# Moving two thirds of a block attention into the first feed-forward network's steps

**Trace summary.** How to read it: one execution, slowest core, us unless ns; L and a number is a source line. 1 busy time by engine, 2 the same in 40 slices (tenths; PEclk the granted TensorE clock), 3 DMA queues, 4 the chain that set the end, 5 groups by cost and what they waited for, 6 DMA issues and landing times.

```text
span 661.6 us, 8788 instructions
## 1 busy us (share of the span) xinstructions
PE 622.7 (94%) x3000; PEld 489.5 (74%) x3000; DVE 507.5 (77%) x945; ACT 289.5 (44%) x617; POOL 299.3 (45%) x384
## 2 busy tenths in 40 slices
PE   5798889999997999999999949999999999999996
PEld 1556667777785888888888838888888888888884
DVE  2857886888888777788888687777777777777774
ACT  1756874233334333343332452444454444544442
POOL 3946675999222222256999933222222222222220
PEclk9987999999998999999999988999999999999998
DMA  7878661332000000012233210000010000100001
GB/s 277 242 206 249 191 215 33 97 92 68 0 1 0 1 1 0 1 32 81 80 96 95 60 36 1 0 2 0 1 64 0 1 0 2 64 0 1 0 1 64
DMA packets 31436, 38.97 MB, mean 59 GB/s; under 512 B 2400, under 2 KB 18784, under 8 KB 31392
## 3 DMA queue, kind: packets, MB, share of 16 engines
q1 hardware_dynamic: 31392, 38.41, 18.9%
HBM read 34.08 MB, written 3.15 MB: 56 GB/s over the span
## 4 chain that ended last, share of the span: by engine, by line
PE 30%; DVE 26%; issue 23%; ACT 9%; POOL 6%; DMA 4%; SPq 1%; POOLq 0%; ACTq 0%; DVEq 0%
PE ps L499 12%; POOL g_lo L380 6%; DVE tmp_b L725 6%; DVE tmp_a L721 5%; PE ps L458 4%; PE ps L460 4%; PE ps L459 4%; DVE tmp_b L723 4%; ACT tmp_b L601 4%; DVE g_raw L709 4%; DVE tmp_b L727 3%; ACT tmp_b L599 3%; DMA q_t<-q_t_dram 3%; PE ps L414 2%; PE ps L400 2%
## 5 line engine op out<-in xcount | busy, mean ns | idle before, releaser
L380 POOL TENSOR_TENSOR g_lo<-g_raw,g_hi 128x512 fp32r<-128x512 f32 x95 | 126.4, 1330 | 303.6 <-ACT g_hi L576 261.7
L458 PE MATMUL ps<-x_hi,win_hi 128*128 128x512 f32 x384 | 150.9, 393 | 0.0
L459 PE MATMUL ps<-x_lo,win_hi 128*128 128x512 f32 x384 | 150.6, 392 | 0.0
L460 PE MATMUL ps<-x_hi,win_lo 128*128 128x512 f32 x384 | 150.5, 392 | 0.0
L615 ACT ACTIVATE tmp_a<-tmp_b,bias_two 128x512 f32<-128x512 f32 x48 | 34.8, 725 | 145.6 <-DVE tmp_b L754 145.6
L739 DVE TENSOR_SCALAR tmp_b<-tmp_b 128x512 f32<-128x512 f32 x48 | 51.4, 1070 | 59.0 <-ACT tmp_b L611 59.0
L599 ACT ACTIVATE tmp_b<-tmp_b 128x512 f32<-128x512 f32 x48 | 30.4, 633 | 127.8 <-DVE tmp_b L727 127.8
L499 PE MATMUL ps<-wout_hi,g_hi 128*128 128x512 f32 x188 | 75.9, 404 | 10.9 <-DVE x_lo L701 8.4
L458 PEld LDWEIGHTS ps<-x_hi,win_hi 128*128 128x128 f32 x384 | 72.2, 188 | 16.5
L459 PEld LDWEIGHTS ps<-x_lo,win_hi 128*128 128x128 f32 x384 | 72.1, 188 | 16.1
L460 PEld LDWEIGHTS ps<-x_hi,win_lo 128*128 128x128 f32 x384 | 72.1, 188 | 16.1
(11 more groups left out here) (69 smaller groups left out, 1045.2 us busy)
## 6 DMA issues: line engine op xcount, KB each, us to landing
stage_in<-w_in_dram SPq DMA_DIRECT2D x32, 256.0 KB, 2.6
stage_out<-w_out_dram SPq DMA_DIRECT2D x32, 256.0 KB, 2.7
q_t<-q_t_dram SPq DMA_DIRECT2D x12, 512.0 KB, 4.2
v_win<-v_dram SPq DMA_DIRECT2D x24, 192.0 KB
k_t<-k_t_dram SPq DMA_DIRECT2D x8, 384.0 KB, 6.3
v_rows<-v_dram SPq DMA_DIRECT2D x12, 256.0 KB, 6.7
out_dram<-stage_out SPq DMA_DIRECT2D x6, 256.0 KB, 2.0
out_dram<-stage_in SPq DMA_DIRECT2D x6, 256.0 KB, 2.4
```

The lines of the kernel that those rows point to most:

```text
L380: nc.gpsimd.tensor_tensor(g_lo[m % 3][:], g_raw[m % 2][:], g_hi[m % 3][:].bitcast(F32), ALU.subtract).then_inc(g_lo_done, 1)
L458: nc.tensor.matmul(dst, win_hi[c][:, k, :], x_hi[t][:, k, :], start=(k == 0), stop=False)
L459: nc.tensor.matmul(dst, win_hi[c][:, k, :], x_lo[t][:, k, :], start=False, stop=False)
L460: last = nc.tensor.matmul(dst, win_lo[c][:, k, :], x_hi[t][:, k, :], start=False, stop=(k == KD - 1))
```

**Timings so far.**

| what | value |
|---|---|
| time, median of 3 runs | 663.62 us (663.36 to 673.01) |
| the profiled execution's own time | 663.29 us |
| its span in the profile | 661.6 us |
| PE (TensorE matmul) busy | 622.7 us, 94% |
| DVE (VectorE) busy | 507.5 us, 77% |
| ACT (ScalarE) busy | 289.5 us, 44% |
| POOL (GpSimd) busy | 299.3 us, 45% |
| mean ns of the FFN1 operations on DVE, one tile each: L715, L721, L723, L725, L727, L709 (in 140 to 390 us) | 682, 771, 688, 1277, 570, 684 |
| mean ns on ACT: Abs L599, Sin L601, g_hi copy L576, a table load | 633, 725, 622, 1283 |
| mean ns of the attention on DVE (0 to 120 us): mask L650 with its accumulator read, L657, L661, L665 | 269 + 82, 304, 158, 520 |
| mean ns of the attention on ACT: exponential L535 with its accumulator read, copy L543 | 389 + 188, 372 |
| mean ns on POOL: g_lo L380 | 1330 |

**Computes.**

```python
# attention, per head: a band of 31 keys around the query, and 24 block sums
k_sum = k.reshape(B, H, nb, block, D).max(axis=3)      # block = 32, nb = 24
v_sum = v.reshape(B, H, nb, block, D).mean(axis=3)
mask_l = np.abs(pos[:, None] - pos[None, :]) < window  # window = 16
scores_l = np.where(mask_l, scale * q @ k.T, -1e9)
scores_s = scale * q @ k_sum.T + np.log(block)
a = softmax(concatenate([scores_l, scores_s]))
x = a @ concatenate([v, v_sum])
# feed-forward 1, then feed-forward 2
h = x @ w_in;  g = h * np.cos(h);                      x = g @ w_out
h = x @ w_in2; g = h * np.tanh(np.log1p(np.exp(h)));   out = g @ w_out2
```

**Patch.** The work of attention is cut in pairs of units: four query blocks of one pair of heads. The 8 pairs of token tile 0 are done first, by themselves; the 16 pairs of tiles 1 and 2 are done inside FFN1's first 32 steps, one pair per two steps. In these steps h has two PSUM banks in place of four, since attention takes banks 6 and 7. ScalarE changes its function table twice per two steps (Exp, Sin). The second product of FFN1 runs two steps behind (`LAG1`), that of FFN2 three (`LAG2`), and at each new token tile one first product is done ahead of a second product. Weights are loaded straight to where their low part will be, and split there: the staging buffers are gone; ScalarE, not GpSimd, copies the high part of `w_in`. The number of turns is rounded by a conversion to int32, so one VectorE pass goes, and the quarter turn is folded in, so Abs goes. Queries, key windows and value windows are laid out per pair by the host, and loaded per pair.

```diff
...
+def plan(pairs):
+    out = []
+    for j in range(pairs):
+        t, r = j // 8, j % 8
+        p, half = (r % 4, r // 4) if t == 1 else (r // 2, r % 2)
+        group = 2 * t + half
+        out.append((t, p, half, group // 3, NB * group % 12))
+    return out
...
+        win_hi, win_lo, win_raw, wout_hi, wout_lo, wout_raw, chunk_at = [], [], [], [], [], [], []
+        for c in range(C):
+            chunk_at.append(top[0])
+            win_hi.append(place(f"win_hi{c}", [P, KD, P], F32R)[0])
+            lo, at = place(f"win_lo{c}", [P, KD, P], F32R)
+            win_lo.append(lo)
+            win_raw.append(place(f"win_raw{c}", [P, KD, P], at=at)[0])
+            wout_hi.append(place(f"wout_hi{c}", [P, DM], F32R)[0])
+            lo, at = place(f"wout_lo{c}", [P, DM], F32R)
+            wout_lo.append(lo)
+            wout_raw.append(place(f"wout_raw{c}", [P, DM], at=at)[0])
...
+        turns, turns_at = place("turns", [P, T], I32)
+        arg, g1_lo, arg_at = [], [], []
+        for i in range(3):
+            a, at = place(f"arg{i}", [P, T])
+            arg.append(a)
+            arg_at.append(at)
+            g1_lo.append(place(f"g1_lo{i}", [P, T], F32R, at=at)[0])
+        g1_hi, g1_hi_at = [], []
+        for i in range(2):
...
+        def s_bank(j):
+            bank = 0 if j < FIRST and j % 2 else 6
+            return ps[:, bank, 0:KEYS].rearrange("r (i k) -> r i k", i=NB)
+        def pt_bank(j):
+            bank = 1 if j < FIRST and j % 2 else 7
+            return ps[0:KC, bank, :]
+        def o_bank(j):
+            bank = 2 + j % 2 if j < FIRST else 6
+            return ps[:, bank, 0:NB * QB]
...
+        def h_bank(n):
+            return ps[:, 4 + (n % 2 if n < MIX else n % 4), 0:T]
...
+        def tile_ends(n, lag):
+            return n >= lag and (n - lag) % C == C - 1
+        def opens_tile(n):
+            return n >= C and n % C == 0 and n < 2 * STEPS
...
+            def load_keys_q(j):
+                if j >= FIRST + 2:
+                    sp.wait_ge(scores_mm, j - 1)
+                sp.dma_start(keys_ring[j % 2][:, :, 0:WIN], kw[j - FIRST].rearrange("r (i k) -> r i k", i=NB)).then_inc(kq_in[j % 2], 16)
+                sp.dma_start(q_ring[j % 2][:].rearrange("r i h s -> r (i h s)"), q[j]).then_inc(kq_in[j % 2], 16)
+            def load_v(j):
+                if j >= FIRST + 2:
+                    sp.wait_ge(o_mm, j - 1)
+                sp.dma_start(v_ring[j % 2][0:WIN, :, :].rearrange("r i d -> r (i d)"), vw[j]).then_inc(vw_in[j % 2], 16)
+                p, b = PAIR[j][1], PAIR[j][3]
+                sp.wait_ge(vsum_sb, b + 1)
+                sp.dma_start(v_ring[j % 2][WIN:KC, :, :], vsum_part(b, p, NB)).then_inc(vw_in[j % 2], 16)
+            def load_w_in(m):
+                c = m % C
+                if m >= C:
+                    sp.wait_ge(h_mm, STEPS - 2 * C + m + 1)
+                sp.dma_start(win_raw[c][:].rearrange("r k f -> r (k f)"), (w_in1, w_in2)[m // C][c]).then_inc(win_in[c], 16)
+            def load_w_out(m):
+                c = m % C
+                if m >= C:
+                    sp.wait_ge(y_mm, 4 * (STEPS - 2 * C + m + 1))
+                sp.dma_start(wout_raw[c][:], (w_out1, w_out2)[m // C][c]).then_inc(wout_in[c], 16)
...
+            for p in range(NP):
                 load_k(0, p)
-            load_q(1)
-            load_v_win(0)
+                load_q(2 * p)
+                load_q(2 * p + 1)
             load_w(0)
-            load_v_win(1)
-            load_q(2)
-            load_v_rows(1, range(0, 2))
             load_w(1)
-            for g in range(2, NG):
-                load_v_win(g)
-                if g + 1 < NG:
-                    load_q(g + 1)
-                if g in (2, 3):
-                    load_v_rows(1, range(2 * (g - 1), 2 * g))
-                if g == GB - 2:
...
-                    load_w_in(n)
-                if n - LAG - 1 >= C:
-                    load_w_out(n - LAG - 1)
+            sp.wait_ge(vsum_sb, 1)
+            for p in range(NP):
+                sp.dma_start(v_early[WIN:KC, 2 * p:2 * p + 2].rearrange("r j i d -> r (j i) d"),
+                             vsum_part(0, p, 2 * NB)).then_inc(vsum_in[p], 16)
+            for j in (FIRST, FIRST + 1):
+                load_keys_q(j)
+                load_v(j)
+                load_w(j - FIRST + 2)
+            for p in range(NP):
+                load_k(1, p)
+            v_rows_load(sp, 1)
+            for c in range(4, FIRST):
+                load_w(c)
+            sp.wait_ge(o_mm, FIRST)
+            load_w(8)
+            load_w(9)
+            for j in range(FIRST + 2, PAIRS):
+                load_keys_q(j)
+                if j == FIRST + 2:
+                    load_w(10)
+                    load_w(11)
+                if j == FIRST + 3:
+                    load_w(12)
+                    load_w(13)
+                if j == FIRST + 4:
+                    sp.wait_ge(ksum_done, B * NP)
...
+            def add_maxima(j):
+                t, p, half, b, block0 = PAIR[j]
+                if j >= FIRST:
+                    pool.wait_ge(ksum_done, b * NP + p + 1)
+                if j >= FIRST + 2:
+                    pool.wait_ge(scores_mm, j - 1)
+                nc.gpsimd.tensor_scalar(keys_tile(j)[:, :, WIN:KC], ksum[:, b, p, :].unsqueeze(1).broadcast_to([P, NB, NS]),
                                         1.0, 0.0, ALU.mult, ALU.add).then_inc(keys_ready, 1)
+            def split_in(m):
+                c = m % C
+                pool.wait_ge(win_hi_done, m + 1)
+                nc.gpsimd.tensor_tensor(win_lo[c][:], win_raw[c][:], win_hi[c][:].bitcast(F32),
+                                        ALU.subtract).then_inc(win_split, 1)
+            def split_out(m):
+                c = m % C
+                pool.wait_ge(wout_in[c], 16 * (m // C + 1))
+                nc.gpsimd.tensor_scalar(wout_hi[c][:], wout_raw[c][:], 1.0, 0.0, ALU.mult, ALU.add).then_inc(wout_hi_done, 1)
+                pool.wait_ge(wout_hi_done, m + 1)
+                nc.gpsimd.tensor_tensor(wout_lo[c][:], wout_raw[c][:], wout_hi[c][:].bitcast(F32),
+                                        ALU.subtract).then_inc(wout_split, 1)
+            def g_lo_part(n):
+                pool.wait_ge(g_hi_done, n + 1)
+                if n < STEPS:
+                    nc.gpsimd.tensor_tensor(g1_lo[n % 3][:], arg[n % 3][:], g1_hi[n % 2][:].bitcast(F32),
+                                            ALU.subtract).then_inc(g_lo_done, 1)
+                else:
+                    pool.wait_ge(y_mm, 4 * (n - 2))
...
+                if FIRST - 1 <= i < FIRST - 1 + EARLY_CHUNKS:
+                    split_in(i - FIRST + 1)
             for n in range(2 * STEPS + 1):
+                j = FIRST + n // 2
+                if n < MIX and n % 2 == 0 and j + 2 < PAIRS:
+                    add_maxima(j + 2)
+                if n + EARLY_CHUNKS < C:
+                    split_in(n + EARLY_CHUNKS)
+                    split_out(n + EARLY_CHUNKS)
                 if 1 <= n < 2 * STEPS:
-                    m = n - 1
-                    pool.wait_ge(g_hi_done, m + 1)
-                    if m >= 3:
-                        pool.wait_ge(y_mm, 4 * (m - 2))
-                    nc.gpsimd.tensor_tensor(g_lo[m % 3][:], g_raw[m % 2][:], g_hi[m % 3][:].bitcast(F32),
...
+            def scores(j):
+                if j < FIRST:
+                    pe.wait_ge(q_in[j], 16)
+                else:
+                    pe.wait_ge(kq_in[j % 2], 32 * ((j - FIRST) // 2 + 1))
+                pe.wait_ge(keys_ready, j + 1)
+                if 2 <= j <= FIRST:
+                    pe.wait_ge(masked, NB * (j - 1))
+                if j > FIRST:
+                    pe.wait_ge(masked, NB * j)
+                if j >= FIRST + 2:
+                    pe.wait_ge(x_lo_done, j - 1)
+                for i in range(NB):
+                    last = nc.tensor.matmul(s_bank(j)[:, i, :], q_tile(j)[:, i, :, :].rearrange("r h q -> r (h q)"),
+                                            keys_tile(j)[:, i, :], start=True, stop=True)
                 last.then_inc(scores_mm, 1)
...
-            def first_product(ff, s, k_from=0, k_to=KD):
-                t, c = s // C, s % C
-                n = ff * STEPS + s
-                if n == 0:
-                    pe.wait_ge(vsum_sb, B)
-                if n == 1:
-                    pe.wait_ge(masked, 2 * NU)
-                if n in (2, 3):
-                    pe.wait_ge(x_lo_done, NG - 3 + n)
-                if s < C:
+            def first_product(n, k_from=0, k_to=KD):
+                ff, t, c = n // STEPS, n % STEPS // C, n % C
+                if n == 1 and k_from == 0:
+                    pe.wait_ge(vsum_sb, 1)
+                if n % STEPS < C:
                     pe.wait_ge(win_split, ff * C + c + 1)
                 if c == 0 and ff == 1:
                     pe.wait_ge(x2_lo_done, 4 * (t + 1))
-                if n >= 4:
```

(235 more changed lines are left out.)

654 lines of the change are left out of this document (291 added, 363 removed).

**Estimate beforehand.** Bounds: attention running alone with no engine full up to 105.3 us, then PE. 663.6 - 56 (start) - 6 (chain) - 3 (tile openings) + 50 (attention on PE) = 648.6 us; less idling gives 646 us, range 633 to 663.

**Outcome.** The kernel now needs 3.2% less time.

| | before | after |
|---|---|---|
| median of 4 runs | 663.49 us | 642.73 us (639.48 to 645.47) |
| ratio | | 0.9684, 95% interval 0.9643 to 0.9726 |
| span of the profiled execution | 661.6 us | 643.0 us |
| PE busy | 622.7 us, 94% | 608.7 us, 95% |
| DVE busy | 507.5 us | 464.3 us |

What follows compares the result with a forecast made beforehand.

Steps and rivals of the forecast that it cites:

- 3 us less from the new order where tiles open: Between 330 and 400 us: reordered tile openings save perhaps 3 us of the 8.4 us that PE idles.
- some 2.6 us less from idling: Last stage of attention, whose slots are not full: less idling takes the sum from 648.6 to 646 us.
- The start, 56 us earlier: Attention ahead of FFN1: with only 8 of 24 pairs left there, first h ready near 49 us, 56 us earlier.
- twelve slots of 3.4 us from 9 us on: Attention ahead of FFN1: first keys at about 9 us, then twelve slots, a pair in about 3.4 us.
- Attention on PE, 1.55 us per unit, 50 us: Inside FFN1: 32 attention units at 1.55 us each add 50 us on PE; a mixed step takes 7.05 us.
- The rest keeps up with PE: Mixed steps: DVE's 11 us plus two 0.8 us waits, and ACT's about 10 us, fit in 14.1 us per two steps.
- The chain, 6 us: FFN1: the shorter argument chain takes up to 0.37 us from each of about 16 steps, 6 us.
- The rival of the forecast: Mixed steps: table loads and waits land in the loop, 8.0 us each, 676 us; slower by over 2% had chance 0.11.

**Why the prediction came out, and which of its steps did not.**

**The main cause.** The kernel went from 663.5 to 642.7 us for two reasons. The larger is the shorter argument chain, one VectorE pass and one ScalarE pass (Abs) less per step of FFN1: put alone into the old kernel it gave 649.5 us, 13.4 us less, and VectorE's waits for the cosine there fell from 25.0 to 1.2 us. The other is that PE (TensorE) does the attention of token tiles 1 and 2 between the products of FFN1, in what are called mixed steps here. With the attention of these tiles left out, the old kernel with the shorter chain fell by 49.7 us and the changed one by 39.4 us: moved, the same work is 10.3 us cheaper, of which the rest of the rebuilding took back 3.6 us. The chain pays without the move, but the move doesn't pay without the chain: the changed kernel with only the old chain put back took 671.1 us, 8 us more than the kernel before.

**The forecast** was 646 us, made of 56 us less at the start, 50 us more on PE, 6 us less from the chain, 3 us less from the new order where tiles open and some 2.6 us less from idling. That it came within 3.3 us is luck in part, since errors of up to 16 us cancelled. By the stretches of the two profiles, the start gave 2.9 us less than forecast and what lies behind step 47 2.1 us less, and nothing answers to the 2.6 us for idling. In steps 0 to 47 the forecast had 50 - 6 = 44 us more, and 39.1 - 3.7 = 35.4 us came: its price for attention on PE was 16 us too high, and against that stood 7.4 us in the first twelve steps that it had at nothing. What the chain did in each of these stretches can't be read off them, since it also sets how long the mixed steps take.

**The start, 56 us earlier: near, 53.1 us, by two errors that cancelled.** The first h was taken up at 52.15 us (105.24 us before). The forecast had twelve slots of 3.4 us from 9 us on. The first scores came at 14.3 us, as PE waited for queries, but the slots took (48.2 - 14.3) / 12 = 2.8 us: 5.3 us late, 7 us less for the twelve, and another 3.9 us to the first h. The forecast had put ScalarE alone at 3.3 us a slot, by adding exponentials (0.39 us) and their accumulator reads (0.19 us), and these overlap: in the changed kernel exponentials start 0.38 us apart. Waits of PE in the first 60 us:

```profile
PE ps L513 <- DMA q_early<-q_dram: 10.4, 2, 8.8
PE ps L528 <- DVE probs L818: 2.3, 2, 1.6
PE ps L544 <- DMA v_early<-vsum: 1.6, 1, 1.6
```

**Attention on PE, 1.55 us per unit, 50 us: too high.** Where PE is the limit (from step 12 on it had no gap), two mixed steps took 13.20 us and two unmixed ones 2 x 5.53 = 11.06 us. That it is the limit there was tried: with the score matmuls of a pair done twice, 0.89 us more of PE, two of these steps took 0.89 us more. A pair costs 2.14 us, a unit 1.07 us, and 16 pairs 34 us. The term came from busy times of short groups of matmuls, and these run on past the start of the next group. In the timeline of the changed kernel:

```profile
78.63 1.04 PE L513 MATMUL ps<-keys_ring,q_ring 128*128 128x120 f32 x8
79.44 0.48 PE L569 MATMUL ps<-x_hi,win_hi 128*128 128x512 f32 x1
...
82.30 0.60 PE L528 MATMUL ps<-ident,probs 128*120 128x128 f32 x4
82.65 0.48 PE L608 MATMUL ps<-g_hi,wout_hi 128*128 128x512 f32 x1
```

The scores are busy for 1.04 us, but the next matmul starts after 0.81 us; the transposes 0.60 and 0.35 us. In a stream without gaps, starts count. In the old stage PE was idle between many of its short groups, and the whole length of each was counted.

**"The rest keeps up with PE" (two steps in 14.1 us): it didn't up to step 12, and did after.** The forecast added up each engine by itself, 11 us for VectorE and 10 us for ScalarE, both below PE's 14.1 us. But they wait for each other, and the round through both is longer than either sum. From step 4 to 12 two steps took 14.06 us, 0.86 us more than PE needs, and from 84 to 124 us the chain of waits has no matmul in it (that 14.06 is near the 14.1 us that PE was thought to need is chance). Start, us, what:

```profile
101.21 0.69 DVE arg L834
...
104.14 0.41 DVE x_lo L823
...
106.63 1.40 DVE arg L846
...
108.05 0.72 ACT arg L758
...
108.79 1.28 ACT L739
...
110.39 1.32 ACT probs L675 x7
111.71 0.51 ACT g_hi L705
112.22 0.48 ACT probs_t L685
112.70 0.52 ACT win_hi L698
...
113.24 1.17 ACT L754
...
114.53 0.73 ACT arg L758
...
115.29 0.69 DVE arg L834
```

ScalarE goes from one cosine (L758) to the next in 6.5 us: load the Exp table (L739), four exponentials, three copies, load the Sin table (L754). The other 7.6 us are VectorE's, from the product with the cosine (L834) at 101.21 us by the normalisation, x_lo and the reduction of the argument to the next cosine: one round of the two engines is two steps. The copy of `w_in` (L698, 0.5 us of the ring) is in it only up to step 11, and with the last of them the steps fall to 13.20 us. That the copy makes this difference wasn't tried: GpSimd's splits of the first chunks end at the same steps, and beside a split VectorE's clamp (L846) takes 1.40 us of the ring in place of 0.43 us. The fall isn't attention's alone: with the pairs left out, two steps of the changed kernel took 11.1 to 12.0 us between steps 2 and 12, mostly 11.7 us, and 11.1 us from there on.

Four such rings make 3.4 us of the first twelve steps. Another 4.6 us are lost once, in steps 2 to 4, which took 17.76 us: PE waited 2.96 us for ScalarE's copy of batch 1's value sums (L689), and the next eight matmuls of the feed-forward product ran at the lower clock, starts 0.43 us apart.

```profile
67.50 0.65 PE L528 MATMUL ps<-ident,probs 128*120 128x128 f32 x4 [2.96 <-ACT vsum L689]
67.88 0.70 PE L608 MATMUL ps<-g_hi,wout_hi 128*128 128x512 f32 x1
```

A table load took 1.28 us, and the function behind it started at once: the load at 108.79 us ends at 110.07 us, and the first exponential starts at 110.08 us. The Trainium skill, "ScalarE: Activation LUTs", section "What ACT_TABLE_LOAD costs", has the same 1283 ns, and some 1380 ns of draining beside it for each switch of sets. The trace agrees on the first; it shows nothing of the second here: Sin ended at 108.77 us and the load began at 108.79 us. With the second, a ring of two loads would be 2.8 us longer by an estimate from the page's figure.

**The chain, 6 us: too low; 13.4 us alone, 28.4 us in the changed kernel.** In proportion this is the step that failed most. It took 0.37 us from 16 steps, by the steps seen at 5.86 us. It left out that VectorE's delay piles up while PE still looks full, and comes back as PE's waits where a token tile ends: 4.1 and 8.4 us in the old kernel, 0 and 3.0 us with the shorter chain alone, and 2.6 us less of matmuls at the lower clock behind them. The forecast saw the 8.4 us and put them down to the order of products at a tile opening, worth 3 us; what lies behind step 47 came out only 0.9 us shorter in the changed kernel, and 1.2 us shorter with the chain alone in the old order, so no gain from the new order shows. It was not tried by itself. And it took the room in the mixed steps as given, where the chain makes it: with the old chain, two of the first mixed steps took 16.6 us.

Part of the chain's price is GpSimd. The same VectorE pass (clamp, L846) in two steps of the changed kernel, with GpSimd at work and without:

```profile
106.04 1.69 POOL L419 TENSOR_TENSOR wout_lo<-wout_raw,wout_hi 128x512 fp32r<-128x512 f32 x1
...
106.63 1.38 DVE L846 TENSOR_SCALAR arg<-arg 128x512 f32<-128x512 f32 x1
...
112.73 0.43 DVE L846 TENSOR_SCALAR arg<-arg 128x512 f32<-128x512 f32 x1
```

1.38 us beside a GpSimd split, 0.43 us while GpSimd was idle. The Trainium skill, "SBUF — State Buffer", section "SBUF: two separate sides", calls the port pair that VectorE and GpSimd share an exclusive lock, which a GpSimd instruction or a VectorE pass in a two-port mode holds for the whole instruction. The trace agrees in the main: the 1.38 us pass ends at 108.01 us, 0.3 us behind the split's 107.73 us; had all of its own 0.43 us come behind the split, it would have ended 0.15 us later than it did. The pass that the change removes, from SBUF to SBUF, is of this kind: 0.42 us at the median and up to 1.35 us in the kernel before.

**The rival of the forecast** (every table load and wait lands in the loop, 8.0 us per mixed step, 676 us in all) holds in its mechanism up to step 12, at 7.0 us a step. With the old chain put back the first mixed steps took 8.3 us, but from step 12 on 6.6 us: the 671.1 us of that kernel come in part from elsewhere, 11.1 us of them from the unmixed steps 32 to 47, which the rival doesn't name.

**What to carry to other kernels.**

Work that leaves the bottleneck idle is worth moving under a stage where that engine is full only if the other engines' loop in that stage has room first: here one pass less on VectorE and one on ScalarE turned a move, with its rebuilding, that cost 8 us into one that gained 7 us. To see whether there is room, add up the round through the engines that wait for each other, not each engine by itself. Price small groups of matmuls by the distance between starts in a full stream, not by busy time. And when an engine looks full, compare the steps that it and its partner did in the same window: a debt of less than a step, 15.7 against 14.9 in 86 us, showed up later, at the next barrier, as a wait of 8.4 us.

**What was not expected of the hardware.**

- Removing one 0.42 to 1.35 us pass on VectorE and one 0.63 us pass on ScalarE took 25.0 us of VectorE's waits for ScalarE down to 1.2 us.
- After waiting 8.39 us in the kernel before, PE started its matmuls 0.43 us apart, at the lower clock, against 0.23 us, for eleven matmuls; after waits of 1.2 and 2.3 us at the same place in the changed kernel they kept to the full clock (1.00 from 352 to 383 us). Elsewhere in that kernel PE ran eight matmuls at the lower clock after a wait of 2.96 us (67.50 us) and after one of 2.47 us (627.55 us).
- In the attention stage ahead of FFN1 a pair takes ScalarE at least 3.3 us by the sum of its mean times; the slots took 2.8 us. The exponential's accumulator read (0.19 us) and the next exponential overlap: the starts of two exponentials are 0.38 us apart, not 0.58 us.
